# Attention and two MLPs on one core: accumulations first in VectorE's order, row factors spread later, one more lone attention step, first loads cut

**Trace summary.** How to read it: one execution, slowest core, us unless ns; L and a number is a source line. 1 busy time by engine, 2 the same in 40 slices (tenths; PEclk the granted TensorE clock), 3 DMA queues, 4 the chain that set the end, 5 groups by cost and what they waited for, 6 DMA issues and landing times.

```text
span 968.1 us, 15530 instructions
## 1 busy us (share of the span) xinstructions
PE 942.7 (97%) x5224; PEld 852.7 (88%) x5224; DVE 624.3 (64%) x1156; ACT 468.7 (48%) x898; POOL 496.7 (51%) x401
## 2 busy tenths in 40 slices
PE   7989999999999999899999999999999999999998
PEld 5868878877888888778888889999999999999998
DVE  6865666755658655576775556866677665656555
ACT  4744335433444433333432226665767566665642
POOL 2433543644437455353333347776676866666651
PEclk9989999999999999999999999999999999999999
DMA  6613243224331322312222221222223212242211
GB/s 207 207 45 96 75 131 104 80 90 134 111 103 65 111 67 97 99 66 77 65 66 60 59 77 50 76 72 65 66 66 131 73 57 77 64 143 65 65 44 66
DMA packets 44357, 84.00 MB, mean 87 GB/s; under 512 B 5008, under 2 KB 6416, under 8 KB 44304
## 3 DMA queue, kind: packets, MB, share of 16 engines
q1 hardware_dynamic: 43872, 82.95, 27.5%
q10 hardware_dynamic: 432, 0.43, 0.1%
HBM read 78.64 MB, written 4.72 MB: 86 GB/s over the span
## 4 chain that ended last, share of the span: by engine, by line
PE 83%; DVE 4%; DMA 3%; POOL 3%; ACT 2%; issue 2%; SPq 1%; DVEq 0%; ACTq 0%; POOLq 0%
PE bank L615 73%; PE bank L530 3%; DMA raw_w<-weights 3%; PE bank L554 3%; POOL w_lo L401 2%; PE bank L542 1%; DVE acc L1116 1%; ACT w_hi L850 1%; PE bank L527 1%; PE bank L565 1%; DVE acc L1043 1%; DMA k_sb<-kT 1%; DVE hid L1103 0%; PE bank L584 0%; PE bank L577 0%
## 5 line engine op out<-in xcount | busy, mean ns | idle before, releaser
L401 POOL TENSOR_TENSOR w_lo<-raw_w,w_hi 128x512 fp32r<-128x512 f32 x168 | 223.8, 1353 | 304.6 <-ACT w_hi L850 304.6
L615 PE MATMUL bank<-x_hi,w_hi 128*128 128x384 f32 (+3 forms) x816 | 295.4, 362 | 2.2 <-POOL x_lo L453 1.6
L615 PE MATMUL bank<-x_hi,w_lo 128*128 128x384 f32 (+3 forms) x816 | 290.8, 356 | 0.0
L615 PE MATMUL bank<-x_lo,w_hi 128*128 128x384 f32 (+3 forms) x816 | 290.7, 356 | 0.0
L615 PEld LDWEIGHTS bank<-x_hi,w_hi 128*128 128x128 f32 x816 | 154.8, 190 | 17.1 <-issue 1.8
L615 PEld LDWEIGHTS bank<-x_hi,w_lo 128*128 128x128 f32 x816 | 154.6, 189 | 16.0
L615 PEld LDWEIGHTS bank<-x_lo,w_hi 128*128 128x128 f32 x816 | 155.0, 190 | 14.2
L615 PE MATMUL bank<-w_hi,w2o_hi 128*128 128x384 f32 x384 | 129.0, 336 | 1.9 <-DVE acc L1212 1.9
L401 POOL TENSOR_TENSOR w2o_lo<-raw_w,w2o_hi 128x512 fp32r<-128x512 f32 x48 | 68.7, 1453 | 118.2 <-ACT w2o_hi L850 118.2
L615 PE MATMUL bank<-w_lo,w2o_hi 128*128 128x384 f32 x384 | 129.0, 336 | 0.0
L615 PE MATMUL bank<-w_hi,w2o_lo 128*128 128x384 f32 x384 | 128.9, 336 | 0.0
(11 more groups left out here) (78 smaller groups left out, 1407.0 us busy)
## 6 DMA issues: line engine op xcount, KB each, us to landing
raw_w<-weights SPq DMA_DIRECT2D x240, 256.0 KB, 2.7
q_sb<-qT SPq DMA_DIRECT2D x16, 288.0 KB, 3.2
k_sb<-kT SPq DMA_DIRECT2D x32, 144.0 KB, 3.8
v_sb<-v_local SPq DMA_DIRECT2D x8, 390.0 KB, 4.7
out<-acc SPq DMA_DIRECT2D x2, 1536.0 KB, 6.4
v_sb<-v_strided SPq DMA_DIRECT2D x8, 325.0 KB, 4.1
out<-acc SPq DMA_DIRECT2D x4, 384.0 KB, 2.5
mask_sb<-consts_bf ACTq DMA_DIRECT2D x1, 224.0 KB, 3.8
```

Of the source, the lines that this page charges most:

```text
L401: nc.gpsimd.tensor_tensor(lo, raw_w[:, i, :], hi.bitcast(F32), ALU.subtract).then_inc(w_split[i], 1)
L615: mm = nc.tensor.matmul(ps[:, 0:width], w[:, col:col + P], x, start=(first and p == 0), stop=(last and p == 2), skip_group_check=True)
```

**Old kernel.**

| what | value |
|---|---|
| median of 3 runs | 967.67 us |
| the profiled execution's own time | 969.93 us |
| its span in the trace | 968.1 us |
| PE (TensorE matmul) busy | 942.7 us, 97% |
| DVE (VectorE) busy | 624.3 us, 64% |
| ACT (ScalarE) busy | 468.7 us, 48% |
| POOL (GpSimd) busy | 496.7 us, 51% |
| mean granted TensorE clock | 0.993 |
| of 0 to 60 us, the lone steps: PE busy, DVE busy | 49.5 us, 46.0 us |
| 60 to 75 us: PE busy, granted clock | 14.3 us, 0.79 |
| DVE busy in 112 to 187 us, 413 to 488 us | 50.9 us, 57.4 us |

**Reference program.**

```python
# q, k, v: (4, 8, 576, 64); heads 0-3 local (window of 32 keys), heads 4-7 strided (every 32nd key)
scores = scale * q @ k.T ; masked ; softmax ; attn_out = probs @ v
x = attn_out as (2304, 512)
# MLP 1, d_ff = 1536
xn  = x / sqrt(mean(x * x) + 1e-6) * rms_g
g   = xn @ w_gate
x   = (silu(g) * (xn @ w_val)) @ w_out
# MLP 2, d_ff = 2048
h   = maximum(x @ w_in, 0)
out = (h * h) @ w_out2
```

**Patch.** In a chunk beside attention VectorE does the additions of the first two down tiles ahead of the silu product, and the same in the late chunks; the scaling of a batch by its row factors is split over two chunks and its low halves come a chunk later. TensorE spreads the row factors after the value products instead of before them. One more attention step (23 for 22) runs alone. The first unit's q and k are loaded in two parts, 192 of 576 columns first, and the first group waits for these alone. The output banks of the attention's value products swap parity, one of the two zeroing writes moves from VectorE to GpSimd, and SyncE's and VectorE's loops over b are written out.

```diff
@@ -50,6 +50,7 @@
 VMAX = L_TILES * 2 * VW
+FIRST = 2 * LQ
 MASK_L = 0
@@ -123,8 +124,8 @@
-R_SSQ, R_SPREAD, R_SCALE, R_LOW = 6, 7, 8, 9
-R_READY = 10
+R_SSQ, R_SPREAD, R_SCALE, R_LOW, R_LAST = 6, 7, 8, 9, 10
+R_READY = 11
 W_STEP, W_EVERY = 3, 6
@@ -209,6 +210,7 @@
         masks_in = sem("masks_in")
+        first_in = sem("first_in")
         strided_in = sem("strided_in")
@@ -338,9 +340,16 @@
-            for u in range(2):
-                load_qk(u, u)
-                sp.dma_start(v_sb[:, u, :], v_local[u]).then_inc(v_in[u], 16)
+            begin, rest = slice(0, FIRST), slice(FIRST, S)
+            sp.dma_start(q_sb[:, 0, begin], qT[0, :, begin]).then_inc(first_in, 16)
+            sp.dma_start(k_sb[0:D, 0, 0, begin], kT[0, 0:D, begin]).then_inc(first_in, 16)
+            sp.dma_start(k_sb[D:P, 0, 1, begin], kT[0, D:P, begin]).then_inc(first_in, 16)
+            sp.dma_start(q_sb[:, 0, rest], qT[0, :, rest]).then_inc(q_in[0], 16)
+            sp.dma_start(k_sb[0:D, 0, 0, rest], kT[0, 0:D, rest]).then_inc(k_in[0], 16)
+            sp.dma_start(k_sb[D:P, 0, 1, rest], kT[0, D:P, rest]).then_inc(k_in[0], 16)
+            sp.dma_start(v_sb[:, 0, :], v_local[0]).then_inc(v_in[0], 16)
+            load_qk(1, 1)
+            sp.dma_start(v_sb[:, 1, :], v_local[1]).then_inc(v_in[1], 16)
             load_part1(0, 0, first=True)
@@ -348,8 +357,9 @@
             load_part1(2, 2)
-            for t in range(GROUPS + GPU, PROLOGUE + 1, GPU):
+            for t in range(GROUPS + GPU, PROLOGUE, GPU):
                 load_units(*divmod(t, GROUPS))
+            load_units(1, GROUPS - 1)
@@ -359,9 +369,8 @@
-            with sp.Fori(1, B - 1) as b:
+            for b in range(1, B):
                 early_block(b)
-            early_block(B - 1)
@@ -453,7 +462,7 @@
-            def attention_step(batch, s, drain=False):
+            def attention_step(batch, s, drain=False, low=R_LOW):
@@ -464,13 +473,14 @@
                     squares_of(batch - 1, 3)
-                if s == R_SCALE and not start:
+                if s == low and not start:
                     low_of_batch(batch - 1)
+            nc.gpsimd.memset(k_sb[0:D, :, 1, :], 0.0).then_inc(zeroed, 1)
             nc.gpsimd.memset(zero[:, :], 0.0).then_inc(zero_set, 1)
...
             for t in range(PROLOGUE):
-                attention_step(*divmod(t, GROUPS))
+                attention_step(*divmod(t, GROUPS), low=R_SCALE)
                 part, i = divmod(t - W_STEP, W_EVERY)
@@ -511,7 +521,10 @@
                 g, n = GROUP[s], GROUPS * batch + s
-                if g.i == 0:
+                begins = isinstance(batch, int) and batch == 0 and g.u == 0
+                if begins and g.i == 0:
+                    pe.wait_ge(first_in, 48)
+                if g.i == (1 if begins else 0):
                     arrivals = 2 * batch + g.u // 2 + 1
@@ -551,7 +564,7 @@
                     v0 = (g.tiles[t] * 2 + h) * VW
-                    last = nc.tensor.matmul(o_ps[s % ring][0:g.nq, m * VW:(m + 1) * VW],
+                    last = nc.tensor.matmul(o_ps[(s + 1) % ring][0:g.nq, m * VW:(m + 1) * VW],
                                             probsT[0:g.nk, s % 2, m * g.nq:(m + 1) * g.nq],
@@ -676,15 +689,15 @@
                     sum_squares(batch, xT_ps)
+                value(n, slot, j)
                 if s == R_SPREAD:
...
                     spread_half(batch, 0, xT_ps)
-                value(n, slot, j)
+                if i:
+                    down(n - 1, before, before, n - 1, (2, 3), EARLY_BANKS)
                 if s == R_SPREAD:
...
                     spread_half(batch, 1, xT_ps)
-                if i:
-                    down(n - 1, before, before, n - 1, (2, 3), EARLY_BANKS)
                 attention_step(batch, s, 1, drain)
@@ -889,8 +902,8 @@
-            def high_of_batch(b):
-                for k in range(KC):
+            def high_of_batch(b, tiles):
+                for k in tiles:
                     act.wait_ge(normed, KC * b + k + 1)
@@ -903,7 +916,7 @@
                 if batch and s == R_SCALE:
-                    high_of_batch(batch - 1)
+                    high_of_batch(batch - 1, range(KC))
                 attention_step(batch, s, 2)
@@ -914,14 +927,14 @@
                 activate(n, slot, gate_ps, ACT.Tanh)
+                if s in (R_LOW, R_LAST):
+                    high_of_batch(batch - 1, range(*HALVES[s - R_LOW]))
                 if s == R_SPREAD:
...
                     copy_spread(batch - 1, 1, xT_ps)
-                if s == R_SCALE:
-                    high_of_batch(batch - 1)
                 attention_step(batch, s, 1, drain)
@@ -1020,7 +1033,7 @@
                 g = GROUP[s]
-                o = o_ps[s % ring][0:g.nq, 0:g.nb * VW].rearrange("p (b v) -> p b v", v=VW)
+                o = o_ps[(s + 1) % ring][0:g.nq, 0:g.nb * VW].rearrange("p (b v) -> p b v", v=VW)
                 dve.wait_ge(o_done, n + 1)
@@ -1035,19 +1048,19 @@
-            def norm_step(b, s):
-                if s == R_SCALE:
-                    dve.wait_ge(spread_copied, 2 * b + 2)
-                    for k in range(KC):
-                        x = acc[:, k, bass.ds(b * S, S)]
-                        nc.vector.scalar_tensor_tensor(out=x, in0=x, scalar=gam[:, k:k + 1], in1=rinv_all[:, :],
-                                                       op0=ALU.mult, op1=ALU.mult).then_inc(normed, 1)
-                if s == R_LOW:
-                    for k in range(*HALVES[1]):
-                        dve.wait_ge(x_hi_done, KC * b + k + 1)
-                        nc.vector.tensor_tensor(x_lo[:, k, bass.ds(b * S, S)], acc[:, k, bass.ds(b * S, S)],
-                                                x_hi[:, k, bass.ds(b * S, S)].bitcast(F32),
-                                                ALU.subtract).then_inc(x_ready[1], 1)
+            def scale_batch(b, tiles):
+                dve.wait_ge(spread_copied, 2 * b + 2)
+                for k in tiles:
+                    x = acc[:, k, bass.ds(b * S, S)]
+                    nc.vector.scalar_tensor_tensor(out=x, in0=x, scalar=gam[:, k:k + 1], in1=rinv_all[:, :],
+                                                   op0=ALU.mult, op1=ALU.mult).then_inc(normed, 1)
+
+            def low_of_batch(b):
+                for k in range(*HALVES[1]):
+                    dve.wait_ge(x_hi_done, KC * b + k + 1)
+                    nc.vector.tensor_tensor(x_lo[:, k, bass.ds(b * S, S)], acc[:, k, bass.ds(b * S, S)],
+                                            x_hi[:, k, bass.ds(b * S, S)].bitcast(F32),
+                                            ALU.subtract).then_inc(x_ready[1], 1)
@@ -1132,15 +1145,16 @@
             nc.vector.memset(k_sb[D:P, :, 0, :], 0.0).then_inc(zeroed, 1)
-            nc.vector.memset(k_sb[0:D, :, 1, :], 0.0).then_inc(zeroed, 1)
             nc.vector.memset(ones[:, :], 1.0).then_inc(ones_set, 1)
...
                 batch, s = divmod(t, GROUPS)
-                if batch:
-                    norm_step(batch - 1, s)
+                if batch and s == R_SCALE:
+                    scale_batch(batch - 1, range(KC))
+                if batch and s == R_LOW:
+                    low_of_batch(batch - 1)
                 if batch and s == R_SSQ:
@@ -1151,10 +1165,13 @@
                 batch, s, drain = beside(b, i)
-                norm_step(batch - 1, s)
-                double_silu(n, slot)
                 if i:
                     add_tiles(KC * (n - 1), before, (0, 1), EARLY_BANKS, fresh=i == 1)
+                double_silu(n, slot)
+                if s in (R_SCALE, R_LOW):
+                    scale_batch(batch - 1, range(*HALVES[s - R_SCALE]))
+                if s == R_LAST:
+                    low_of_batch(batch - 1)
                 if s == R_SSQ:
@@ -1166,22 +1183,18 @@
                 width, width_before = (BLK if x % LATE < LATE - 1 else LAST for x in (i, i - 1))
-                double_silu(n, i % 2, width)
                 if width == BLK:
                     add_tiles(KC * (n - 1), before, (0, 1), LATE_BANKS, width_before, fresh)
+                double_silu(n, i % 2, width)
                 finish_gated(n, i % 2, width)
...
             early_chunk(1, 0)
-            with dve.Fori(1, B - 1) as b:
+            for b in range(1, B):
                 for half in range(2):
...
                     early_chunk(b, i)
-            for half in range(2):
-                dve.wait_ge(x_ready[half], 2 * (B - 1))
-            for i in range(1, PARTS1 + 1):
-                early_chunk(B - 1, i)
             for half in range(2):
...
             for i in range(1, 4 * LATE + 1):
```

**After the run.** The kernel now needs 1.4% less time.

Over four runs each the kernel after takes 953.84 us (953.32 to 954.39) and the kernel before 967.16 us (966.43 to 967.7): the ratio is 0.9863, with a 95% interval of 0.9846 to 0.988, so 13.3 us faster. The profiled execution of after took 954.39 us with a span of 952.6 us, that of before 969.93 us with 968.1 us; the two traces are thus 15.5 us apart.

What follows compares the result with a forecast made beforehand. TensorE, busy 942.7 of 968.1 us, was taken to bound the kernel almost everywhere. Terms 1.9 + 1.0 + 1.3 + 4.1 = 8.3 us off, kept as 7, gave 960.7 us, range 956 to 966.

Steps and rivals of the forecast that it cites:

- The extra lone step: Before the first gate product: one more attention step fills 1.6 us idle, delays the gate about 1.2; net 1.0 us off.
- of these 8.2 us I take half: Beside attention: TensorE's waits for diag (2.7 us) and accumulations (3.3 and 2.2 us); half, 4.1 us, taken off.
- The order of additions and silu: Beside attention: accumulations ahead of VectorE's silu free output banks earlier; part of the 4.1 us, not sized alone.
- half of the clock's 2.6: First 13 gate products, 0.43 us apart at a low clock, cost 2.6 us; a filled gap saves half, 1.3 us.
- The start: First product's 7.1 us wait for k: requesting a third of q and k first starts it near 5 us; 1.9 off.
- silu coming later is free: Chunks beside attention: silu comes up to 1.3 us later, but the gate bank is needed only a chunk later; no cost.
- does not fall behind: Opposing case: VectorE late by 0.3 us in each of 36 attention chunks eats everything, 971 us; chance of slower 0.05.
- The cut from 8.3 to 7 us: Whole kernel: the summed gain of 8.3 us was lowered to 7 because such gaps partly reopen.

**Why the prediction was right in direction and too small.**

The forecast was 960.7 us, 956 to 966, that is 7 us off; the measured 953.84 us, 13.3 us off, lies below the range. What bounds the kernel was right: TensorE is busy 97% of the span before and 98% after, and the gain is its idle time and its stretches at half clock. The sizes were not.

**The main cause.** TensorE hardly stands idle any more once the lone steps are over (0.5 us of listed waits beside attention, for 8.2 before), its 1.6 us of idle time ahead of the first gate product is filled, and the half clock behind that idle time is gone with it. Two parts of the change carry most of this. The additions ahead of the silu took 5.75 us off when put alone on the kernel before, and cost 6.3 us when undone in the kernel after (4.7 us of it seen in the trace). The extra lone step took 5.4 us off when put alone on the kernel before. The spread behind the value products is worth 4.0 us (undone: 957.8 us) and the split of the scaling 1.8 us (undone: 955.6 us). These sum to about 17 us for 13.3 measured. Two were measured alone and two by undoing them, each with the clock's noise of 1 to 2 us in it, so part of the 4 us between is overlap and part may be noise; which parts overlap was not tried.

**The step that failed: "of these 8.2 us I take half".** The forecast summed TensorE's waits beside attention, 2.7 us for diag and 5.5 us for accumulations, and took 4.1 us, since records of the trace were said to be missing there and a wait can be succeeded by another. Neither reason held. Both traces hold the same 5224 products, and the waits were not succeeded: 0.5 us of them is left, and in the traces the two stretches beside attention work are 4.7 and 6.3 us shorter, 11.0 us in all. Of what goes beyond the 7.7 us of waits that ended, about half is the clock: in the kernel before TensorE stood still 2.8 us for diag in the last batch, and the granted clock of the 5.4 us behind it was 0.68, which cost 1.6 us. The forecast priced half clock behind one gap only, the one ahead of the gate products, and left this second one out. The other 1.7 us are not put down to single rows; a wait costs more than its listed idle time (where 1.05 us are listed, in the kernel before at 421.4 us, two products start 1.44 us apart for 0.23 elsewhere). These two traces are 15.5 us apart and the medians 13.3, so some 2 us of such sums are of these executions alone.

**The order of additions and silu** was argued as freeing banks earlier, which was right, but its reason was not seen. VectorE waited 67 us between 60 and 430 us for ScalarE's tanh, which was late because ScalarE first made high parts of weights, and additions that were ready stood behind that wait. This happens wherever the tanh is late, so no single row shows its whole size. With only the order undone VectorE waits for tanh 36 times, 75 us, for 12 times and 18 us in the kernel after, and TensorE waits for accumulations 2.9 and 0.7 us, for 0.5. With only the order changed, on the kernel before, the 67 us became 10.2. A first theory after the result, that the order is worth under 1 us, fell with that run.

**The extra lone step** was forecast at 1.0 us net plus 1.3 us, half of the clock's 2.6. The gate products started 0.5 us later, not 1.2, for a step that costs 2.2 us between MLP products; and all 13 products that had run 0.43 us apart now run 0.23 us apart. 2.2 - 0.5 + 2.6 is 4.3 us, and the traces show 4.5 us up to there. Halving the clock's 2.6 was the other term sized too small. The clock did fall once in the kernel after, among the lone steps (granted clock 0.74 over 52 to 55 us and 0.69 over 55 to 58), where VectorE is busy 2.9 of 3 us. That cost nothing: from the start of the 21st attention step to that of the 24th the kernel after takes 13.5 us, as does the kernel with the lone step alone, where the clock stayed up.

**The start** was forecast at 1.9 us and gave nothing that can be told from the noise. The first product does start 1.5 us earlier, but the second unit's k is asked for 1.8 us later and the fourth attention step waits 1.4 us for it; in the other traces with the split that step starts no earlier either. With the first loads whole again the kernel took 953.3 us, no slower than with them cut. The forecast checked that the rest of the first unit would be in time, and did not check the next unit. Up to the first products of MLP 1 the forecast came close, 4.2 us for 4.5 in the traces, but by luck: 1.9 us for the start stood in for the half of the clock's 2.6 us that had been left out.

**What was right:** silu coming later is free, the late chunks do not change (118.35 us with either order), and VectorE, at 66% of the span, does not fall behind.

**The cut from 8.3 to 7 us** "as such gaps partly reopen" had no row behind it, and went the wrong way.

**What to carry to other kernels.**

On an engine that works in order, look at what stands behind each long wait: if it depends on another engine's late result, put work ahead of it that is already ready and that frees a buffer for the bottleneck. Price an idle gap of TensorE by the gap and by the products behind it: compare their distance with that of later ones of the same shape. When loads are cut to start earlier, follow every later load in the same queue to the step that needs it.

**What the runs showed of the hardware.**

The granted clock has two levels in these traces, full and half. After idle time of 1.6 us (with further gaps in the 10 us before it) and of 2.8 us the products of 512 columns ran 0.43 us apart, for 0.23 at the full clock. It also fell near 600 us, behind an idle time of 1.9 us, and among the lone steps of the kernel after, behind 1.05 and 0.5 us within 2 us. The Trainium skill, in "TensorE: Matmul & The Clock Gate", section "What's actually happening", says that the default is the halved clock and that activity releases it; the traces agree: between the first products and the last ones half clock came only behind such gaps, and the first product of the kernel after took 0.63 us for 0.39 of one of the same shape 7 us later. It did not fall every time: after the same 2.8 us wait it fell in three traces and stayed up in a fourth, and near 600 us it fell in five of eight.

Small VectorE operations took far longer beside GpSimd. The kernel before, VectorE's timeline of 380 to 420 us:

```profile
401.83 0.16 DVE L1063 TENSOR_TENSOR rinv_sq<-rinv 96x6 f32<-96x6 f32 x1
402.03 1.18 DVE L1065 TENSOR_TENSOR rinv_ms<-rinv_sq,ms 96x6 f32<-96x6 f32 x1
403.24 1.20 DVE L1067 TENSOR_SCALAR correction<-rinv_ms 96x6 f32<-96x6 f32 x1
404.48 1.18 DVE L1070 TENSOR_TENSOR rinv_better<-rinv,correction 96x6 f32<-96x6 f32 x1
```

and GpSimd's in the same kernel:

```profile
401.90 3.75 POOL L401 TENSOR_TENSOR w_lo<-raw_w,w_hi 128x512 fp32r<-128x512 f32 x3 [6.04 <-ACT w_hi L850]
```

Operations on 96x6 elements took 1.18 to 1.20 us each beside three GpSimd subtractions of 1.25 us each, and the same three 0.16 to 0.17 us in the lone steps and in the two batches between, where GpSimd had none running. That is about 3 us more on the way to diag, as much as the 2.8 us that TensorE waited for it. They take as long in the kernel after (1.19 to 1.22 us at 385 us), where TensorE has other products to make meanwhile. "SBUF — State Buffer" of the Trainium skill, section "SBUF: two separate sides", calls the port pair that VectorE and GpSimd share an exclusive lock held for a whole instruction; the durations agree with it. That moving the GpSimd work away would remove the wait was not tried.
